# Attention of batch 1 cut into units and placed between the dense products of batch 0

## What was changed

- Pairs 0 to 3 (batch 0) still run two at a time. At levels 1 to 5 ScalarE first copies the right blocks of R into a buffer RM, which is zero where the other head's rows are, in two instructions. TensorE then makes one matmul for a half of 128 keys with both heads in column tiles (64 columns, 128 rows deep), where there were two matmuls of 64 rows. Levels alternate between two PSUM banks.
- Pair 4's levels run alone, among the tails of pairs 2 and 3. Then the transform of batch 0 starts. The tail of pair 4, and pairs 5, 6 and 7 whole, are cut into units (a level, a transpose, a part of the state chain, an output phase) and a table `plan` places them between the dense products of batch 0's transform and of its two MLP chunks. They use the old form of the scores, one pair at a time.
- The transform of batch 1 follows the two MLP chunks of batch 0; then come batch 1's chunks and the second MLP as before. The hidden products of the chunks of batch 0 have two PSUM banks in place of three.
- Each pair has its own buffers. Loads of weights start earlier: GpSimd subtracts six of the first MLP's weight pieces (now half as long) while pairs 0 to 3 run, and the transform's tables are loaded later.
- The statistics of the first norm are taken for three token tiles at a time in place of six.

```diff
@@ plan of units
+        plan = {("tokens", 0): [("prepare", 5), ("kt", 4)],
+                ("tokens", 1): [("kv", 4), ("chain", 4, 1, 3)],
+                ("tokens", 2): [("chain", 4, 4, 7)],
+                ("tokens", 3): [("chain", 4, 8, 10)],
+                ("tokens", 4): [("within", 4, 0)],
+                ("channels", 0): [("within", 4, 1)],
+                ("channels", 1): [("across", 4)],
+                ("channels", 2): [("score", 5, 0)],
+                ("channels", 4): [("score", 5, 1)],
+                ("channels", 5): [("score", 5, 2)],
+                ("channels", 6): [("score", 5, 3)]}
+        gaps = [(n, f, part) for n in range(2) for f in range(KF + 2) for part in range(2) if (f < KF if part == 0 else f >= 2)]
+        def tail(q, more):
+            return [[("kt", q)] + more, [("kv", q), ("chain", q, 1, 3)], [("chain", q, 4, 7)], [("chain", q, 8, 10)],
+                    [("within", q, 0)], [("within", q, 1)], [("across", q)]]
+        levels = [[("score", 5, 4)], [("score", 5, 5)]] + tail(5, [("prepare", 6)])
+        levels += [[("score", 6, 0)], []] + [[("score", 6, lev)] for lev in range(1, NLEV)] + tail(6, [("prepare", 7)])
+        levels += [[("score", 7, 0)], [], [("fold", 4, 7, 0)], [("score", 7, 1)], [("fold", 4, 7, 1)]]
+        levels += [[("score", 7, lev)] for lev in range(2, NLEV)] + tail(7, [])
+        levels += [[("fold", 7, 8, 0), ("fold", 7, 8, 1)]]
+        plan |= dict(zip(gaps, levels))
@@ ScalarE
+            def right_blocks(q, lev):
+                length = 1 << lev
+                act.wait_ge(s_upr, step(q, lev - 1) + START)
+                if lev >= 3:
+                    act.wait_ge(s_scores, step(q, lev - 2) + START)
+                elif q >= 2:
+                    act.wait_ge(s_scores, step(q - 2, lev + 2 + lev % 2 * 2) + START)
...
+                for a in range(2):
+                    rows = slice(HOLD * a, HOLD * (a + 1))
+                    act.copy(RM[rows, q % 2, lev % 2, :, a, :].rearrange("p c (m l) -> p c m l", l=length),
+                             R[q][rows, :].rearrange("p (c m two l) -> p c m two l", c=NCH, two=2, l=length)[:, :, :, 1, :]
+                             ).then_inc(s_rm, 1)
@@ TensorE, score
                 else:
                     pe.wait_ge(s_upk, step(q, lev - 1) + START)
-                    pe.wait_ge(s_upr, step(q, lev - 1) + START)
-                    pe.wait_ge(s_picked, picks(q, lev - 1) + START)
+                    if q < LANES:
+                        pe.wait_ge(s_rm, copied(q, lev) + START)
+                        pe.wait_ge(s_picked, picks(q, max(lev - 2, 0)) + START)
+                    else:
+                        pe.wait_ge(s_upr, step(q, lev - 1) + START)
+                        pe.wait_ge(s_picked, picks(q, lev - 1) + START)
                 for c in range(NC):
                     for x in range(2):
                         at = slice(c * P + x * C, c * P + (x + 1) * C)
+                        if lev and q < LANES:
+                            last = pe.matmul(right_scores(q, lev)[parts[x], :, c, :], KW[q][:, 0, at],
+                                             RM[:, q % 2, lev % 2, 2 * c + x, :, :], start=True, stop=True)
+                            continue
                         for a in range(2):
@@ GpSimd, front
+            for q in range(2):
+                decays(q, 0)
+            for lev in range(NLEV):
+                for q in range(2):
+                    level(q, lev)
+                if lev == 1:
+                    pool.dma_start(W1H[:, :], w1).then_inc(s_cast1, 16)
+                if lev == 3:
+                    low_piece(0)
...
+            low_piece(1)
+            for lev in range(NLEV):
+                for q in range(2, 4):
+                    level(q, lev)
+                if 1 <= lev < 5:
+                    low_piece(lev + 1)
...
@@ TensorE, first MLP
-                        pe.wait_ge(s_hl, n * KF + max(f - 2, 0) + START)
+                        pe.wait_ge(s_hl, n * KF + max(f - (1 if n < 2 else 2), 0) + START)
                         for q in range(KD):
                             cols = slice(q * F1 + f * P, q * F1 + (f + 1) * P)
-                            last = product(PS[:, 2 + f % 3, 0:TC], (W1H[:, cols], W1L[:, cols]),
+                            last = product(hidden_bank(n, f), (W1H[:, cols], W1L[:, cols]),
                                            (UTH[:, q, :], UTL[:, q, :]), q == 0, q == KD - 1)
                         last.then_inc(s_h, 1)
+                        if n < 2:
+                            attend((n, f, 0))
...
+                        if n < 2:
+                            attend((n, f, 1))
@@ TensorE, order of the stages
-            for i in range(NIT + 1):
...
-            transform(0, True)
-            transform(B - 1, False)
...
+            for lev in range(NLEV):
+                for q in range(2):
+                    score(q, lev)
+            for lev in range(NLEV):
+                for q in range(2, 4):
+                    score(q, lev)
...
+            for lev in range(NLEV):
+                score(4, lev)
...
+            for n in range(CHUNKS):
+                if n % 2 == 0:
+                    transform(n // 2)
...
+                mlp_chunk(n)
```

More of the change, by code:

```diff
@@ L336, in _ @@
             load_v(1)
-            for q in range(2, KEEP_KW):
+            for q in range(2, LANES + 1):
                 load_kw(q)
@@ L340, in _ @@
                 load_v(q)
-            for q in range(KEEP_KW, KEEP_R):
+            for n in range(8):
+                load_piece(n)
+            sp.wait_ge(s_y, 4 + START)
+            load_kw(5)
+            load_r(5)
+            load_v(5)
+            for n in range(8, first_pieces):
+                load_piece(n)
+            for q in range(6, NPAIR):
+                sp.wait_ge(s_y, q - 1 + START)
+                load_kw(q)
                 load_r(q)
                 load_v(q)
[L344 to L359, removed]
+            for n in range(first_pieces, len(pieces)):
                 if n == first_pieces:
@@ L405, in update_r @@
                                    ).then_inc(s_upr, 1)
[L407 to L419, removed]
@@ L470, in _, with level, low_piece @@
+            def level(q, lev):
+                update_r(q, lev)
+                if lev < NLEV - 1:
+                    decays(q, lev + 1)
+            def low_piece(n):
+                w, high, low, at = pieces[n]
                 pool.wait_ge(s_raw[n % 2], 16 * (n // 2 + 1) + START)
+                if n < first_pieces:
+                    pool.wait_ge(s_cast1, 16 if n < first_pieces // 2 else 32)
+                else:
+                    pool.wait_ge(s_cast2, 16 * 3)
                 pool.tensor_tensor(low[:, at:at + PIECE], RAW[:, n % 2, :], high[:, at:at + PIECE].bitcast(F32),
@@ new lines, in _ @@
+            low_piece(1)
[4 more added lines that the diff above has]
+                    low_piece(lev + 1)
+                if lev == 4:
+                    decays(4, 0)
+            pool.wait_ge(s_y, 1 + START)
+            for dst, src in ((TABH, dft[0]), (TABL, dft[1])):
+                pool.dma_start(dst[:, :], src).then_inc(s_tab, 16)
+            for lev in range(5):
+                level(4, lev)
@@ new lines, in _ @@
+            pool.wait_ge(s_y, 3 + START)
+            pool.dma_start(W2H[:, :], w2).then_inc(s_cast1, 16)
+            fold(0, 0)
+            level(4, 5)
+            fold(0, 1)
+            fold(0, 2)
+            low_piece(6)
+            low_piece(7)
+            decays(5, 0)
+            level(5, 0)
+            level(5, 1)
+            first_deviation(0)
+            for lev in range(2, NLEV):
+                level(5, lev)
+            first_deviation(1)
+            for n in range(8, first_pieces):
+                low_piece(n)
@@ new lines, in _ @@
+            for q in range(6, NPAIR):
+                decays(q, 0)
+                for lev in range(NLEV):
+                    level(q, lev)
+            for g in range(NC // 2):
+                fold(1, g)
+            for n in range(2, 2 * B):
+                first_deviation(n)
+            pool.wait_ge(s_fb, B * NC + START)
+            for w_, high_, _, _ in weights[2:]:
+                pool.dma_start(high_[:, :], w_).then_inc(s_cast2, 16)
+            for n in range(first_pieces, len(pieces)):
+                low_piece(n)
@@ L555, in store_y, with attend @@
                 rows_x = X[:, b * NC * D:(b + 1) * NC * D].rearrange("p (c d) -> p c d", d=D)[:, :, col:col + PW]
-                at = 4 + 2 * (q % 2)
+                y = (tail_bank(q, 0), tail_bank(q, 1))
+                at = 4 + 2 * (q % 2) if q < LANES else 5
                 act.copy(rows_x.rearrange("p c (a e) -> p a c e", a=2),
                          PS[:, at:at + 2, 0:NC * HD].rearrange("p a (c e) -> p a c e", c=NC)).then_inc(s_x, 1)
-            for i in range(NIT + 1):
-                before, pair = (2 * i - 2, 2 * i - 1), (2 * i, 2 * i + 1)
```

(244 more changed lines are left out.)

559 lines of the change are left out of this document (260 added, 299 removed).

## The program it belongs to

```python
# 1. attention with decay, token by token
for t in range(S):
    cur = einsum('bhd,bhe->bhde', u[None] * kt, vt)
    y[:, :, t] = einsum('bhd,bhde->bhe', rt, state + cur)
    state = wt[..., None] * state + einsum('bhd,bhe->bhde', kt, vt)
x = y.transpose(0, 2, 1, 3).reshape(B, S, H * D)
# 2. Fourier mixing over tokens and channels, then an MLP
mixed = real(fft(fft(x, axis=1), axis=2))
u = x + mixed
un = (u - mean(u)) / sqrt(var(u) + 1e-6)
x = u + maximum(un @ w_ch1, 0) @ w_ch2          # 384 -> 1536 -> 384
# 3. gated MLP with a product over tokens
h = gelu(x @ w_in); u, v = halves(h)             # 384 -> 1024
gated = u * (w_sg @ layernorm(v) * g_ln + b_sg)
out = x + gated @ w_out
```

## The kernel as it stood

| | |
|---|---|
| Time, median of 3 | 481.1 us |
| The profiled execution, its own time | 481.64 us |
| Its span | 479.8 us |
| Mean granted TensorE clock | 0.925 |
| TensorE (PE) busy | 419.3 us, 87% |
| VectorE (DVE) busy | 246.8 us, 51% |
| GpSimd (POOL) busy | 167.0 us, 35% |
| ScalarE (ACT) busy | 125.0 us, 26% |

### Profiler output for the unedited kernel

One profiled execution on the slowest core, in us unless ns is written; L12 is line 12 of the kernel. 1 busy time (PEld: TensorE's weight loads), 2 busy tenths in 40 slices (PEclk: granted clock), 3 DMA queues, 4 the chain that ended last, 5 costly groups with the idle time before them and its releaser, 6 DMA issues.

```text
span 479.8 us, 12604 instructions
## 1 busy us (share of the span) xinstructions
PE 419.3 (87%) x5312; PEld 406.9 (85%) x5312; DVE 246.8 (51%) x496; ACT 125.0 (26%) x259; POOL 167.0 (35%) x172
## 2 busy tenths in 40 slices
PE   0578675687767999899999999999999999999997
PEld 0567675576757999799999999999989999989997
DVE  0548637738434679533412322321269775389572
ACT  0333325021032411111211211121145521257120
POOL 1769547748371759519700000000001601007000
PEclk9957669788786999899999999999999999999999
DMA  7983017100004526865200000000000000100002
GB/s 233 370 319 133 6 44 296 49 3 5 4 3 164 233 68 197 282 277 157 107 0 0 0 0 0 0 1 0 1 1 1 0 1 34 67 0 1 1 1 98
DMA packets 8690, 37.87 MB, mean 79 GB/s; under 512 B 1216, under 2 KB 3008, under 8 KB 7872
## 3 DMA queue, kind: packets, MB, share of 16 engines
q1 hardware_dynamic: 7632, 24.16, 14.5%
q0 software_dynamic: 1008, 12.99, 7.0%
HBM read 34.78 MB, written 2.36 MB: 77 GB/s over the span
## 4 chain that ended last, share of the span: by engine, by line
PE 58%; DVE 1%; issue 0%; ACT 0%; ACTq 0%; DVEq 0%
PE PS L966 19%; PE PS L964 19%; PE PS L965 19%; PE PS L1114 1%; DVE ME L795 1%; PE PS L1103 1%; DVE BN L789 0%; DVE HL L834 0%; DVE OUT L951 0%; DVE X L787 0%; ACT HH L621 0%; DVE BN L800 0%; DVE MV L791 0%; ACTq L629 0%; DVEq L794 0%
## 5 line engine op out<-in xcount | busy, mean ns | idle before, releaser
L834 DVE SCALAR_TENSOR_TENSOR HL<-PS,HH 128x384 fp32r<-128x384 f32 x48 | 26.6, 557 | 97.5 <-ACT HH L621 97.4
L988 PE MATMUL PS<-R,KW 64*64 64x64 f32 x1920 | 50.0, 269 | 19.6 <-issue 13.4
L988 PEld LDWEIGHTS PS<-R,KW 64*64 64x64 f32 x1920 | 45.6, 177 | 23.2 <-issue 18.7
L404 POOL TENSOR_TENSOR R<-R,WP 128x384 f32<-128x384 f32 x40 | 43.8, 1097 | 41.8 <-PE PS L988 41.5
L478 POOL COPY XB<-X 128x384 f32<-128x384 f32 x12 | 6.2, 534 | 145.9 <-PE PS L1114 145.9
L621 ACT ACTIVATE HH<-PS 128x384 fp32r<-128x384 f32 x48 | 23.4, 492 | 120.8 <-PE PS L966 113.4
L964 PE MATMUL PS<-W2H,HH 128*128 128x384 f32 x144 | 48.9, 340 | 2.4 <-DVE HL L834 2.4
L696 DVE TENSOR_TENSOR KW<-KW,WP 128x384 f32<-128x384 f32 x40 | 28.7, 717 | 40.2 <-PE PS L988 40.0
L964 PE MATMUL PS<-UTH,W1H 128*128 128x384 f32 x144 | 48.7, 338 | 0.3 <-DVE UTL L818 0.3
L966 PE MATMUL PS<-W2H,HL 128*128 128x384 f32 x144 | 48.7, 338 | 0.0
L965 PE MATMUL PS<-W2L,HH 128*128 128x384 f32 x144 | 48.6, 337 | 0.0
(11 more groups left out here) (128 smaller groups left out, 977.9 us busy)
## 6 DMA issues: line engine op xcount, KB each, us to landing
KW<-kw_dram SPq DMA_DIRECT2D x8, 768.0 KB, 6.6
RAW<-w_dram SPq DMA_DIRECT2D x6, 768.0 KB, 4.3
R<-r_dram SPq DMA_DIRECT2D x8, 384.0 KB, 12.4
V<-v_dram SPq DMA_DIRECT2D x8, 288.0 KB, 11.5
W1H<-w_dram POOLq DMA_DIRECT2D x1, 2304.0 KB, 9.1
W2H<-w_dram POOLq DMA_DIRECT2D x1, 2304.0 KB, 14.8
SGH<-w_sgt_dram POOLq DMA_DIRECT2D x1, 2304.0 KB, 12.7
RAW<-w_sgt_dram SPq DMA_DIRECT2D x3, 768.0 KB, 4.3
```

The source lines that it names most:

```text
L404: pool.tensor_tensor(right, right, left_decay.broadcast_to([P, S // length // 2, length]), ALU.mult).then_inc(s_upr, 1)
L834: dve.scalar_tensor_tensor(HL[:, f % HSLOT, :], PS[:, 2 + f % 3, 0:TC], 0.0, HH[:, f % HSLOT, :].bitcast(F32), ALU.max, ALU.subtract).then ...
L988: last = pe.matmul(scores(q)[parts[x], a, c, :], keys, queries, start=True, stop=True)
```

## Timing with the edit

Run time went up by 2.9%.

The change made the kernel slower: 493.2 us (median of 4, 490.7 to 494.9) against 480.5 us before, a ratio of 1.0286 with a 95% interval of 1.0193 to 1.0378. That interval is wholly above 1, but its lower end is just under 2%. Measured once more on chip 1, the same kernel took 494.6 us against 477.2 us, a ratio of 1.0401 (1.0322 to 1.0480), more than 2% slower without doubt. The forecast was 467 us. The profiled execution took 493.37 us over a span of 491.6 us.

A forecast was written before the change was run, and what follows sets the result against it. Attention's front was taken as bound by latency and its own chains, the dense part as keeping TensorE full. 481 - 55 + 30 + 14 - 1 = 469 us, less 2 us for fewer low-clock stretches: 467 us, range 452 to 483.

The forecast's parts named there:

- What the front gives back: Attention front: pairs 0 to 3 and pair 4's scores stay, ending at 93 us, not 148; gives back 55 us.
- the gain of the masked copies and the cost of GpSimd's weight subtractions cancel: Front: 120 issues saved a pair were let cancel against added ScalarE copies in the chain and GpSimd's weight subtractions.
- TensorE's time for the units: Dense part: 1,430 instructions moved in, at the front's full-clock 21 ns each, add 30 us.
- Waits on VectorE: Dense part: VectorE's work between scores outlasts nine dense matmuls (1.56 us) by 0.4 to 0.5 us; 18 levels, 8 us.
- 6 us for states, outputs and transitions: Dense part: about 6 us for the moved pairs' states, outputs and transitions, beside the 8 us for levels.
- Batch 1's transform alone costs 2 us more: Batch 1's transform loses its overlap with batch 0's statistics, costing 2 us.
- Batch 0's statistics are filled, minus 3 us: Batch 0's statistics, before its transform, are now filled with other work, saving 3 us.
- The way to the other side: Dense part: VectorE or GpSimd delay some 50 units 1 us each, front awaits weights; 50 us not 14, about 503; slower 0.13.

## Afterwards

### Why the prediction was wrong

The main cause of the measured outcome: taking 3.75 of 8 pairs out of the front gave back 53.5 us, and putting them between dense products cost 65 us there. Of the 65 us, about 38 us is TensorE's own time in the inserted matmuls and about 27 us is holes, stretches at a low clock and other losses at the seams. The largest single hole is that the inputs of pair 6 were loaded too late. With only those loads issued earlier the kernel took 482.4 us against 476.6 us before on the same chip, 1.1% slower, where the change as it stood had been 2.9% and 4.0% slower. With the first six weight subtractions of GpSimd also moved from attention's levels to behind them, it took 471.6 us, 0.9% faster than before. So what decides that the change is slower and not faster is two queues in which attention's work stands behind weights; what keeps the gain small even without them is the price of the matmuls.

Point by point:

- **What the front gives back: 55 us, its end at 93 us.** Right in its size, by luck in its working. The last score of pair 4 ended at 92.0 us, and batch 0's transform started 53.5 us earlier than before (in two more executions of the same instructions it started 1.5 and 3.8 us later than that). The step behind it, that the gain of the masked copies and the cost of GpSimd's weight subtractions cancel, was wrong: with the old form of the scores the ratio to the kernel before did not change measurably (1.0349 against 1.0286 and 1.0401), while with the subtractions moved the kernel took 10.8 us less (482.4 to 471.6 us, pair 6's loads early in both). GpSimd was busy 30.0 of 30 us from 40 to 70 us and waited 5.5 us for the weights W1H with attention's updates behind. With the subtractions moved, the last score ended at 85.4 and 83.8 us in two runs; so the forecast was met because the rest of the front was 7 to 9 us quicker than forecast, about what the subtractions cost.
- **TensorE's time for the units: 30 us, from 1,430 instructions at 21 ns.** Under-sized; it measures about 38 us. Dense products normally start 0.17 us apart. A level of 48 instructions moves the next one by 1.12 - 0.17 us and the one after by another 0.10, 1.05 us in all, which is 22 ns an instruction and close. But an output phase has 24 instructions and costs the same 1.03 us, 43 ns each. A pair alone is 6 x 1.05 + 4.75 (its tail) = 11.05 us, and three pairs and a tail are 37.9 us. With pair 6's loads issued earlier, batch 0's chunks still took 29.9 us more than batch 1's, for 14 x 1.05 + 3 x 4.75 = 29.0 us of units. And with the score matmuls of three pairs doubled, the kernel took 12.0 us more.
- **Waits on VectorE of 0.4 to 0.5 us a level, 8 us.** Too high. Most levels passed without a wait; from 189 to 233 us the next dense product comes 1.12 or 1.13 us after the last for every level. VectorE's 0.68 + 0.72 us fits between two scores.
- **6 us for states, outputs and transitions.** This is the step that failed. With the 8 us above, the prediction had 14 us for everything beside TensorE's own time, and about 27 us came. It priced each unit by its own operations and never followed the queues that feed them. Loads of pair 6 stood behind weight pieces 8 to 11, these behind GpSimd's subtractions, and these behind pair 5's last level: an 8.57 us hole and a granted clock of 0.64 over the 14 us behind its start. With the loads issued earlier, batch 0's MLP chunks took 10.8 us less. Batch 0's transform took 23.6 us more for about 9 us of units. It had holes of 2.96, 0.84, 2.93 and 1.12 us, and its first 19.5 us ran at a granted clock of 0.59, where before only 7.05 us ran at 0.53: 19.5 x 0.41 - 7.05 x 0.47 = 4.7 us more lost to the clock, by my estimate. The 5.5 us that TensorE waited ahead of it, for batch 0's folded input, stayed in every run of the changed kernel; no run tried to close it.
- **Batch 1's transform alone costs 2 us more.** Right: 21.5 against 19.1 us. **Batch 0's statistics are filled, minus 3 us.** Wrong: there was a 2.93 us wait for the normed tokens inside batch 0's transform.
- **The way to the other side (each of some 50 units held up by 1 us, and a front that waits for weights, 503 us).** The second half of it happened: the subtractions of weights cost the front some 10 us. The first did not, as the wait was one of 8.6 us and not fifty of 1 us.

### What to carry to other kernels

Before moving work into a stream that is already full, price it as added time at the new place, by the shift of the next dense instruction and not by instruction counts, and compare with what the old place gives back; here 53.5 us stood against 38 us before any wait, so the margin was 15 us. With both queues cleared, 4 to 5 us of gain came out. Then follow every queue that feeds the moved work, loads above all: an engine that works in order turns one late load into a stop for everything behind it. A unit that only prepares for later (here pair 6's preparation, some 15 us ahead of its first score) should not stand ahead of a step that TensorE needs now; no run moved that unit alone.

### What the runs showed of the hardware

- 64x64 matmuls in fp32 on four parts of the array came at 0.85 us for 48 instructions, 17.7 ns each (1.97 - 1.12 us with the scores doubled). The Trainium skill, "TensorE: Matmul & The Clock Gate", section "Wait — 56ns, not 53.3ns?", has a floor of about 25 ns from start to start however small the matmul's N is. On four tiles the measured mean lies below it, and there the measurement decides.
- ScalarE did nothing for 9.38 us behind a copy that lacked its input, though the relu behind it had its product by 154.8 us and ran only at 162.8. The Trainium skill, "TensorE: Matmul & The Clock Gate", section "Architectural detail: the array is 16× 32×32, not 1× 128×128", states that ScalarE and VectorE are strictly first in, first out; with that the trace agrees.
- VectorE's update of K took 0.56 us at its shortest in the kernel after and 1.05 us on average from 40 to 70 us, where GpSimd was busy all the time. With pair 6's loads earlier and the subtractions later its mean over the kernel was 0.71 us. That GpSimd's work is what lengthens it is likely and not shown.
- After a hole of 5.0 to 5.7 us ahead of it, batch 0's transform ran at a granted clock of 0.78 in both traces of the kernel after and at 0.87 in the runs with pair 6's loads earlier, the subtractions later, or both. The first of these is the same program as the kernel after up to there, so the edit is not the cause; what decides how long TensorE stays at 1.2 GHz, the lower of its two levels, is not settled by these runs. In the kernel after it rose to 2.4 GHz at 117 us, after 9.5 us of work without a hole.
